# The low halves of two parts of z on VectorE, and unit 10's scores in PSUM banks 2 and 3, in a fused attention and mixer kernel

## The chip, the cores and the metric

The kernel runs on one core of a Trainium2 chip. The metric is the device time of one execution in microseconds; several executions are timed and the median is given. A separate execution is recorded by the hardware profiler.

## The reference

Three stages follow each other on 4 batches of 576 tokens with 512 channels. Only the first two bear on this change.

```python
# 1: attention, 8 heads of 64; a window of 32, plain for half the heads, with dilation 4 for the others
scores = np.where(masks, q @ k.T / 8, -1e9)
x = softmax(scores) @ v                      # per batch 576 x 512
# 2: rotary token mixing and a channel layer
theta = x @ w_theta
zr, zi = x * np.cos(theta), x * np.sin(theta)
u = x + einsum('ts,bsd->btd', w_tok_r, zr) + einsum('ts,bsd->btd', w_tok_i, zi)
o = u + np.maximum(u @ w_ch, 0.0)
# 3: relu(o @ w_in) in two halves, one normalised, mixed over tokens and used as a gate, then @ w_out
```

## The kernel before, in words

**Precision by halves.** The matmuls of stages 2 and 3 take each operand as a high half (a cast to fp32r) and a low half (the value minus the high half). `product` (L921) issues three matmuls for each pair of tiles: high by high, high by low, low by high. So every operand needs a cast, mostly on ScalarE, and a subtraction, on VectorE or GpSimd, ahead of TensorE's use.

**One order for all engines.** A list called `order` (L242 to L290) is written out by hand. Each of the five engines walks the whole list and issues, in that order, the instructions that are its own; semaphores hold them back where data or a buffer isn't ready. So an instruction that waits also holds everything behind it on its engine. SyncE issues the loads: q and k (`load_qk`), v (`load_v`), and the weights (`load_w`), the latter into a ring of six staging buffers that `weight_ready` frees.

**Attention.** It goes in 24 units (6 for each batch). For unit i TensorE makes the scores (`score`, L865), VectorE takes the row maximum and subtracts it (`center`, L678), ScalarE takes the exponential, VectorE the sums and reciprocals (`sums`), GpSimd normalises (`normalise`, L449), TensorE transposes (`turn`, L893), ScalarE copies that back to SBUF (`probs_over`, L476), TensorE multiplies with v (`value`, L904), and ScalarE or, for units 6 to 9, VectorE copies the heads into xT (`heads_over`, L700). Scores fill two PSUM banks: 0 and 1, or 5 and 6 for odd units before unit 10 (`scores_at`, L172). The transposes use banks 2 and 3 (`TURNED`), the values bank 4. EARLY is 10: units 0 to 9 are scored ahead of batch 0's mixing, unit 10 behind its first part.

**Mixing of batch 0.** x is handled in five tiles of tokens (the last has 64 tokens). For each, `tile` makes theta, `angle` and `sines` make cosine and sine, and `rotate` (L727, VectorE) multiplies them with the transposed x; the result stays in `trig`. Then `split` makes the high half of that part (`z_hi`, L536, ScalarE) and the low half (`z_lo`, L460, GpSimd; for the last batch L740, VectorE). In batch 0 part j has the two planes of tile j, cosine and sine, 128x1024, but part 4 has one plane of 128x512. The part's low half counts up `z_lo_ready`. The weights w_tok come in nine chunks; GpSimd makes their low halves too (`weight_lo`, L454), one at each `weigh("tok", ...)` in the list.

`front(s)` (L957, TensorE) adds part s into the first two blocks of the mixed result, in PSUM banks 0 and 1. It waits for the low halves of that part and of its chunks of w_tok. The blocks are complete after front(4). Then `residual` (L745, VectorE) adds each to xT and counts up `u_ready`, which frees the bank. The six other blocks of batch 0 are made by `mix` (L970), between the attention units from 10 on.

Around the change the list reads (L253 to L262):

```python
order += [("tile", 0, 4), ("rotate", 0, 3), ("split", 0, 3), ("front", 1)] + weigh("tok", 8)
order += drain(12) + [("rotate", 0, 4), ("split", 0, 4)]
order += [("front", 2)] + drain(13) + [("front", 3)] + [("front", 4)]
order += [("mix", 0, j) for j in range(FRONT)]
```

Here drain(12) gives the transposes of unit 9 and the values of unit 8, drain(13) the values of unit 9. The first two mix entries are only the residuals. Behind them come score 10, mix 2, score 11, mix 3, score 12, the transposes of unit 10, score 13. score(10) is made in banks 0 and 1 and waits until both residuals have read them (L875).

Of the kernel before, what the change touches and what calls it, by code (L numbers as in the profile page):

```python
# [4 lines left out]
B, H, S, D = 4, 8, 576, 64  # L5
# [24 lines left out]
FULL = S // P  # L30
# [51 lines left out]
def build(nc, qk_d, v_d, near_d, mask_d, ident_d, w_d, out_d):  # L82
# [10 lines left out]
    with keep:  # L93
# [3 lines left out]
        def sem(name):  # L97
            return keep.enter_context(nc.semaphore(name))
# [67 lines left out]
        SCORES, EARLY_SCORES, TURNED, VALUES = 0, 5, 2, 4  # L166
        EARLY = 10
# [2 lines left out]
        SPARE = RING[-1]  # L170

        def scores_at(i):  # L172
            return EARLY_SCORES if i % 2 and i < EARLY else SCORES

        def values_at(t):
# [12 lines left out]
        scored, max_ready, centered_ready, exp_ready, sum_ready, den_ready, rden_ready, probs_ready, probs_turned, probsT_ready = (  # L188
            sem(n) for n in ("scored", "max_ready", "centered_ready", "exp_ready", "sum_ready", "den_ready", "rden_ready",
                             "probs_ready", "probs_turned", "probsT_ready"))  # L190
# [3 lines left out]
        whole_ready, turns_ready, abs_ready, trig_ready, z_ready, z_hi_ready, z_lo_ready = (  # L194
            sem(n) for n in ("whole_ready", "turns_ready", "abs_ready", "trig_ready", "z_ready", "z_hi_ready", "z_lo_ready"))
# [18 lines left out]
        def flow(what, upto):  # L214
            made = []
            upto = min(upto, reached[follows[what]] if what in follows else NU)
            for k in range(reached[what], upto):
                made.append((what, k))
                if what in ("score", "value") and k + SLOTS < NU:
                    made.append(("load_qk" if what == "score" else "load_v", k + SLOTS))  # L220
            reached[what] = max(reached[what], upto)
            return made

        def drain(i):

            return flow("turn", i - TURN_LAG + 1) + flow("norm", i) + flow("value", i - LAG + 1)
# [5 lines left out]
        def weigh(name, *which, ahead=STAGES):  # L232

            made = []
            for w in which or range(pieces[name]):
                j = chunk_of[name][w]
                made.append(("weight", j))
                if ahead and j + ahead < len(CHUNKS):
                    made.append(("load_w", j + ahead))
            return made  # L240

        order = [("load_qk", 0), ("load_qk", 1), ("load_qk", 2), ("load_v", 0), ("load_mask",), ("load_v", 1)]  # L242
# [8 lines left out]
        order += [("tile", 0, 2)] + drain(11) + [("rotate", 0, 1), ("split", 0, 1)] + weigh("tok", 6)  # L251
        order += [("tile", 0, 3), ("rotate", 0, 2), ("split", 0, 2), ("front", 0)] + weigh("tok", 7)
        order += [("tile", 0, 4), ("rotate", 0, 3), ("split", 0, 3), ("front", 1)] + weigh("tok", 8)  # L253
        order += drain(12) + [("rotate", 0, 4), ("split", 0, 4)]
        order += [("front", 2)] + drain(13) + [("front", 3)] + [("front", 4)]
        order += [("mix", 0, j) for j in range(FRONT)]
        at = EARLY
# [129 lines left out]
        def splits(b, c):  # L387

            return (b - 1) * KD + NS + c + 1 if b else NS

        def split_part(p, b, j):
            return p[:, :, column(j)] if b else z_planes(p, j)

        def split_at(b, j):
            return (b - 1) * KD + NS + j if b else j
# [51 lines left out]
        @block.gpsimd  # L447
        def _(pool):
            def normalise(t):  # L449
                pool.wait_ge(rden_ready, t + 1)  # L450
                nc.gpsimd.tensor_tensor(probs[:, t % RP], probs[:, t % RP], rden[:, t % 2, :, None].to_broadcast([P, NJ, TK]),  # L451
                                        ALU.mult).then_inc(probs_ready, 1)

            def weight_lo(j):  # L454
                name, src, hi, lo = staged(j)
                nth = chunk_of[name].index(j)
                pool.wait_ge(w_hi_ready[name], nth + 1)
                nc.gpsimd.tensor_tensor(lo, src, hi.bitcast(f32), ALU.subtract).then_inc(weight_ready[name], 1)

            def z_lo(b, j):  # L460
                pool.wait_ge(z_hi_ready, split_at(b, j) + 1)
                nc.gpsimd.tensor_tensor(split_part(z[1], b, j), split_part(trig, b, j), split_part(z[0], b, j).bitcast(f32),  # L462
                                        ALU.subtract).then_inc(z_lo_ready, 1)

            for what, *key in order:
                if what == "norm":
                    normalise(key[0])
                if what == "weight" and CHUNKS[key[0]][0] != "in":
                    weight_lo(key[0])
                if what == "split" and key[0] < B - 1:  # L470
                    z_lo(*key)


# [203 lines left out]
        def _(dve):  # L677
# [60 lines left out]
                nc.vector.tensor_tensor(xs[1][:, n % XS], src, xs[0][:, n % XS].bitcast(f32), ALU.subtract).then_inc(xs_lo_ready, 1)  # L738

            def z_lo(b, j):  # L740
                dve.wait_ge(z_hi_ready, split_at(b, j) + 1)
                nc.vector.tensor_tensor(split_part(z[1], b, j), split_part(trig, b, j), split_part(z[0], b, j).bitcast(f32),
                                        ALU.subtract).then_inc(z_lo_ready, 1)
# [82 lines left out]
            for what, *key in order:  # L826
                if what == "score":
                    center(key[0])
                if what == "norm":
                    sums(key[0])  # L830
                if what == "value" and key[0] in ON_DVE:
                    heads_over(key[0])
                if what == "x":
                    x_lo(key[0] * NS + key[1])
                if what == "tile":
                    b, s = key
                    angle(b * NS + s)
                    if s + XS < NS:
                        x_lo(b * NS + s + XS)
                if what == "rotate":  # L840
                    rotate(key[0] * NS + key[1])
                if what == "split" and key[0] == B - 1:
                    z_lo(*key)
                if what == "mix":
                    residual(*key)
                if what == "weight" and CHUNKS[key[0]][0] == "in":
                    weight_lo(key[0])
                if what == "otail":
                    otail_lo(key[0])
                if what == "u":  # L850
                    lo_of(u, *key, u_hi_ready, u_lo_ready)
                if what == "channel":
                    channel(key[0])
                if what == "o":
                    for n in range(2):
                        lo_of(o, key[0], n, o_hi_ready, o_lo_ready)
                if what == "up":
                    up(key[0])
                if what == "spatial":
                    gate(key[0])  # L860
# [3 lines left out]
        def _(pe):  # L864
            def score(i):  # L865
                slot, at = i % SLOTS, scores_at(i)
                queries = qk[:, slot, 0:QW].rearrange("p (c q) -> p c q", c=PAIRS)
                keys = qk[:, slot, QW:QW + KW].rearrange("p (c k) -> p c k", c=PAIRS)
                first = MASK_AT[i % GB]
                if i == UNITS:  # L870
                    pe.wait_ge(mask_in, 16)
                before = max((j for j in range(i) if scores_at(j) == at), default=None)
                if before is not None:
                    pe.wait_ge(centered_ready, before + 1)
                if i == EARLY:  # L875
                    pe.wait_ge(u_ready, FRONT)
                hides = near[:, P + first * TK:P + first * TK + SW] if first < NEAR else mask[:, (first - NEAR) * TK:(first - NEAR) * TK + SW]
                for c in range(PAIRS):
                    for e in range(2):
                        half = slice(e * D, (e + 1) * D)  # L880
                        nc.tensor.matmul(psum[c * TQ:(c + 1) * TQ, at + e, 0:SW], near[half, e * D:(e + 1) * D], hides[half],  # L881
                                         start=True, stop=False)
                pe.wait_ge(qk_in[slot], 16 * (i // SLOTS + 1))
                for t in range(UT):
                    for c in range(PAIRS):
                        for e in range(2):
                            half = slice(e * D, (e + 1) * D)
                            last = nc.tensor.matmul(psum[c * TQ:(c + 1) * TQ, at + e, t * TK:(t + 1) * TK],  # L888
                                                    queries[half, c, t * TQ:(t + 1) * TQ], keys[half, c, t * TQ:t * TQ + TK],
                                                    start=False, stop=(t == UT - 1))  # L890
                last.then_inc(scored, 1)
# [238 lines left out]
```

## Time and profile before

| | us |
|---|---|
| Median of 3 timed runs | 524.15 |
| Lowest and highest | 524.01, 525.47 |
| The profiled execution, whole | 527.51 |
| Its span in the profile | 525.7 |
| TensorE busy in it | 511.1 (97%) |
| VectorE, ScalarE, GpSimd busy | 273.6, 227.9, 96.7 |

The profiled execution is longer than the timed ones; times read from its trace are compared with its own span. In the rows PE is TensorE's matmuls, PEld its weight loads, DVE VectorE, ACT ScalarE, POOL GpSimd and SP SyncE. A timeline row gives the start and the length in us, the engine, the kernel's line, the operation, what it writes and reads, and in brackets how long the engine was idle before it and what released it. L924 to L926 are the three matmuls of `product`. A duration includes the time that an instruction is held up after it started.

### The profile page before, as it was taken

The page shows a single profiled execution, that of the slowest core. Times are in us where ns is not written, and L with a number is a line of the kernel's source. Part 1 is how long each engine was busy: PE and PEld are TensorE (multiplying, and loading weights), DVE is VectorE, ACT ScalarE, POOL GpSimd, SP SyncE. Part 2 cuts the span into 40 slices and gives each one's busy share as a digit, 9 for nine tenths or more (in the row PEclk, how much of TensorE's full clock was granted, in tenths as well). Part 3 has the DMA queues.
Part 4 walks back from the last instruction along what each step waited for, and adds up shares of the span by engine and source line. Part 5 has one row for each costly group of instructions (what it writes and reads, how often), then busy time and mean ns, then how long its engine had stood idle before and what let it go on. Part 6 is the DMA issues. An engine that isn't in the chain of part 4 may idle for free.

```text
span 525.7 us, 10135 instructions
## 1 busy us (share of the span) xinstructions
PE 511.1 (97%) x4281; PEld 462.6 (88%) x4281; DVE 273.6 (52%) x507; ACT 227.9 (43%) x401; POOL 96.7 (18%) x67
## 2 busy tenths in 40 slices
PE   8879989999999999999999999999999999999996
PEld 4658888889988999899999899898998989989995
DVE  5877547668665514567216726156261462806260
ACT  3776814648452645564016552314223036224221
POOL 1665922008300370305005000000000000000000
PEclk9979999999999999999999999999999999999999
DMA  8996244113400100202004000200002000020002
GB/s 265 312 265 162 82 132 140 37 39 129 123 14 0 46 25 1 80 2 81 1 1 153 24 1 0 81 2 0 1 1 99 2 2 0 1 82 0 1 8 93
DMA packets 14285, 32.73 MB, mean 62 GB/s; under 512 B 1696, under 2 KB 2080, under 8 KB 14240
## 3 DMA queue, kind: packets, MB, share of 16 engines
q1 hardware_dynamic: 13952, 31.79, 20.2%
q8 instruction: 34, 0.56, 0.4%
q10 hardware_dynamic: 288, 0.30, 0.2%
q14 instruction: 11, 0.09, 0.1%
HBM read 27.36 MB, written 4.72 MB: 61 GB/s over the span
## 4 chain that ended last, share of the span: by engine, by line
PE 92%; DVE 3%; DMA 2%; POOL 2%; ACT 1%; issue 0%; DVEq 0%
PE psum L924 27%; PE psum L925 26%; PE psum L926 26%; PE psum L916 3%; PE psum L901 2%; PE psum L888 2%; DMA vv<-v_dram 2%; PE psum L954 2%; PE psum L1010 2%; DVE probs L687 1%; DVE rowmax L683 1%; PE psum L881 1%; POOL z_lo L462 1%; PE psum L1027 1%; POOL probs L451 1%; PE psum L1044 1%
## 5 line engine op out<-in xcount | busy, mean ns | idle before, releaser
L924 PE MATMUL psum<-w_tok_hi,z_hi 128*128 128x288 f32 x288 | 87.3, 303 | 1.1 <-POOL z_lo L462 1.1
L925 PE MATMUL psum<-w_tok_lo,z_hi 128*128 128x288 f32 x288 | 84.8, 295 | 0.0
L926 PE MATMUL psum<-w_tok_hi,z_lo 128*128 128x288 f32 x288 | 84.8, 294 | 0.0
L924 PEld LDWEIGHTS psum<-w_tok_hi,z_hi 128*128 128x128 f32 x288 | 54.0, 188 | 2.5 <-issue 1.4
L925 PEld LDWEIGHTS psum<-w_tok_lo,z_hi 128*128 128x128 f32 x288 | 54.1, 188 | 0.0
L926 PEld LDWEIGHTS psum<-w_tok_hi,z_lo 128*128 128x128 f32 x288 | 54.0, 188 | 0.0
L462 POOL TENSOR_TENSOR z_lo<-trig,z_hi 128x1152 fp32r<-128x1152 f32 (+2 forms) x13 | 32.2, 2473 | 59.4 <-ACT z_hi L540 59.3
L749 DVE TENSOR_TENSOR xT<-psum,xT 128x288 f32<-128x288 f32 x32 | 14.5, 454 | 50.2 <-PE psum L926 50.2
L924 PE MATMUL psum<-w_sp_hi,vn_hi 128*128 128x288 f32 x128 | 38.5, 301 | 0.0
L925 PE MATMUL psum<-w_sp_lo,vn_hi 128*128 128x288 f32 x128 | 37.7, 295 | 0.0
L925 PE MATMUL psum<-o_lo,w_in_hi 128*128 128x288 f32 x128 | 37.7, 295 | 0.0
L926 PE MATMUL psum<-u_hi,w_ch_lo 128*128 128x288 f32 x128 | 37.7, 294 | 0.0
L925 PE MATMUL psum<-u_lo,w_ch_hi 128*128 128x288 f32 x128 | 37.7, 294 | 0.0
L924 PE MATMUL psum<-o_hi,w_in_hi 128*128 128x288 f32 x128 | 37.7, 294 | 0.0
L924 PE MATMUL psum<-u_hi,w_ch_hi 128*128 128x288 f32 x128 | 37.7, 294 | 0.0
L926 PE MATMUL psum<-o_hi,w_in_lo 128*128 128x288 f32 x128 | 37.7, 294 | 0.0
L926 PE MATMUL psum<-w_sp_hi,vn_lo 128*128 128x288 f32 x128 | 37.7, 294 | 0.0
L451 POOL TENSOR_TENSOR probs<-probs,rden 128x576 f32<-128x576 f32 x24 | 27.6, 1149 | 52.6 <-DVE rden L698 52.6
L810 DVE TENSOR_TENSOR psum<-psum,bias 128x288 f32<-128x288 f32 x32 | 14.9, 466 | 40.4 <-PE psum L926 40.4
L924 PE MATMUL psum<-w_theta_hi,xs_hi 128*128 128x512 f32 x80 | 32.8, 410 | 0.0
L926 PE MATMUL psum<-w_theta_hi,xs_lo 128*128 128x512 f32 x80 | 31.6, 395 | 0.0
L925 PE MATMUL psum<-w_theta_lo,xs_hi 128*128 128x512 f32 x80 | 31.5, 394 | 0.0
(147 smaller groups left out, 1228.2 us busy)
## 6 DMA issues: line engine op xcount, KB each, us to landing
qk<-qk_dram SPq DMA_DIRECT2D x24, 416.0 KB, 4.5
vv<-v_dram SPq DMA_DIRECT2D x24, 288.0 KB, 4.3
stage<-w_dram SPq DMA_DIRECT2D x20, 256.0 KB, 3.0
out_dram<-result SPq DMA_DIRECT2D x16, 256.0 KB, 2.0
stage<-w_dram SPq DMA_DIRECT2D x14, 288.0 KB, 6.5
out_dram<-result SPq DMA_DIRECT2D x4, 128.0 KB, 2.3
bias<-w_dram SPq DMA_DIRECT2D x1, 288.0 KB, 2.9
near<-near_dram ACTq DMA_DIRECT2D x1, 224.0 KB, 3.9
```

The source lines that it names most:

```text
L451: nc.gpsimd.tensor_tensor(probs[:, t % RP], probs[:, t % RP], rden[:, t % 2, :, None].to_broadcast([P, NJ, TK]), ALU.mult).then_inc(probs_ ...
L462: nc.gpsimd.tensor_tensor(split_part(z[1], b, j), split_part(trig, b, j), split_part(z[0], b, j).bitcast(f32), ALU.subtract).then_inc(z_lo ...
L749: nc.vector.tensor_tensor(xT[:, c, b, tokens(n)], bank(("mix", k))[:, 0:HALF], xT[:, c, b, tokens(n)], ALU.add).then_inc(u_ready, 1)
L810: nc.vector.tensor_tensor(mixed_v, mixed_v, bias[:, tokens(n)], ALU.add).then_inc(biased, 1)
L888: last = nc.tensor.matmul(psum[c * TQ:(c + 1) * TQ, at + e, t * TK:(t + 1) * TK], queries[half, c, t * TQ:(t + 1) * TQ], keys[half, c, t * ...
L901: last = nc.tensor.transpose(psum[0:TK, TURNED + e, k * P:(k + 1) * P], probs[:, t % RP, j, :], ident[:, :])
L916: last = nc.tensor.matmul(psum[e * D:(e + 1) * D, values_at(t), c * UQ + k * TQ:c * UQ + (k + 1) * TQ], values[:, k, 2 * c + e, :], probsT ...
L924: nc.tensor.matmul(out, sh, mh, start=(first and i == 0), stop=False)
L925: nc.tensor.matmul(out, sh, ml, start=False, stop=False)
L926: last = nc.tensor.matmul(out, sl, mh, start=False, stop=(final and i == len(steps) - 1))
L954: last = nc.tensor.transpose(out[:, column(c)], src, ident[:, :])
L1010: nc.tensor.matmul(outs_n[c + h], vtail[i][half, (b + h) % 2, column(c + h)], W["sp"][j][half, FULL, tokens(n)], start=(which == 0), stop= ...
```

## The change

In batch 0 the low halves of parts 3 and 4 are made by VectorE instead of GpSimd. On VectorE both stand behind rotate(4) in the list (a new entry, `split_lo`), part 4's behind the entry that casts its high half. The casts on ScalarE stay where they are. VectorE's z_lo in batch 0 first waits until j parts before it are complete (`z_lo_ready` at least j). The scores of unit 10 go into banks 2 and 3, behind a wait for ScalarE's copy of unit 9 from there; the wait for the two residuals moves from score(10) to score(11), which uses banks 0 and 1.

```diff
--- before.py
+++ after.py
@@ -170,6 +170,8 @@
         SPARE = RING[-1]
 
         def scores_at(i):
+            if i == EARLY:
+                return TURNED
             return EARLY_SCORES if i % 2 and i < EARLY else SCORES
 
         def values_at(t):
@@ -251,7 +253,7 @@
         order += [("tile", 0, 2)] + drain(11) + [("rotate", 0, 1), ("split", 0, 1)] + weigh("tok", 6)
         order += [("tile", 0, 3), ("rotate", 0, 2), ("split", 0, 2), ("front", 0)] + weigh("tok", 7)
         order += [("tile", 0, 4), ("rotate", 0, 3), ("split", 0, 3), ("front", 1)] + weigh("tok", 8)
-        order += drain(12) + [("rotate", 0, 4), ("split", 0, 4)]
+        order += drain(12) + [("rotate", 0, 4), ("split_lo", 0, 3), ("split", 0, 4), ("split_lo", 0, 4)]
         order += [("front", 2)] + drain(13) + [("front", 3)] + [("front", 4)]
         order += [("mix", 0, j) for j in range(FRONT)]
         at = EARLY
@@ -388,6 +390,10 @@
 
             return (b - 1) * KD + NS + c + 1 if b else NS
 
+        def z_lo_on_dve(b, j):
+
+            return b == B - 1 or (b == 0 and j >= FULL - 1)
+
         def split_part(p, b, j):
             return p[:, :, column(j)] if b else z_planes(p, j)
 
@@ -467,7 +473,7 @@
                     normalise(key[0])
                 if what == "weight" and CHUNKS[key[0]][0] != "in":
                     weight_lo(key[0])
-                if what == "split" and key[0] < B - 1:
+                if what == "split" and not z_lo_on_dve(*key):
                     z_lo(*key)
 
 
@@ -738,6 +744,8 @@
                 nc.vector.tensor_tensor(xs[1][:, n % XS], src, xs[0][:, n % XS].bitcast(f32), ALU.subtract).then_inc(xs_lo_ready, 1)
 
             def z_lo(b, j):
+                if b == 0:
+                    dve.wait_ge(z_lo_ready, j)
                 dve.wait_ge(z_hi_ready, split_at(b, j) + 1)
                 nc.vector.tensor_tensor(split_part(z[1], b, j), split_part(trig, b, j), split_part(z[0], b, j).bitcast(f32),
                                         ALU.subtract).then_inc(z_lo_ready, 1)
@@ -839,7 +847,7 @@
                         x_lo(b * NS + s + XS)
                 if what == "rotate":
                     rotate(key[0] * NS + key[1])
-                if what == "split" and key[0] == B - 1:
+                if what == "split" and key[0] == B - 1 or what == "split_lo":
                     z_lo(*key)
                 if what == "mix":
                     residual(*key)
@@ -873,6 +881,8 @@
                 if before is not None:
                     pe.wait_ge(centered_ready, before + 1)
                 if i == EARLY:
+                    pe.wait_ge(probsT_ready, EARLY)
+                if i == EARLY + 1:
                     pe.wait_ge(u_ready, FRONT)
                 hides = near[:, P + first * TK:P + first * TK + SW] if first < NEAR else mask[:, (first - NEAR) * TK:(first - NEAR) * TK + SW]
                 for c in range(PAIRS):
```

## Rows read from the trace of the kernel before

**Rows 1.** The page: busy us, share of the span, instructions.

```profile
PE 511.1 (97%) x4281; PEld 462.6 (88%) x4281; DVE 273.6 (52%) x507; ACT 227.9 (43%) x401; POOL 96.7 (18%) x67
```

**Rows 2.** TensorE's waits, whole run: engine, line <- releaser: us, times, longest.

```profile
PE psum L924 <- POOL z_lo L462: 1.1, 2, 0.8
...
PE psum L881 <- DVE probs L687: 0.9, 1, 0.9
PE psum L881 <- DVE xT L749: 0.6, 1, 0.6
```

**Rows 3.** TensorE's timeline, 64 to 70 us: start, us, instruction, idle before it.

```profile
64.12 0.92 PE L916 MATMUL psum<-probsT,vv 96*64 96x64 f32 x24
65.36 0.37 PE L924 MATMUL psum<-w_tok_hi,z_hi 128*128 128x288 f32 x1 [0.32 <-POOL z_lo L462]
...
66.89 0.29 PE L926 MATMUL psum<-w_tok_hi,z_lo 128*128 128x288 f32 x1
67.97 0.37 PE L924 MATMUL psum<-w_tok_hi,z_hi 128*128 128x288 f32 x1 [0.78 <-POOL z_lo L462]
...
68.71 0.29 PE L926 MATMUL psum<-w_tok_hi,z_lo 128*128 128x288 f32 x1
69.64 0.32 PE L881 MATMUL psum<-mask,near 64*64 64x288 bf16 x4 [0.64 <-DVE xT L749]
```

**Rows 4.** GpSimd's timeline in the same stretch.

```profile
62.84 2.38 POOL L462 TENSOR_TENSOR z_lo<-trig,z_hi 128x1024 fp32r<-128x1024 f32 x1 [0.51 <-ACT z_hi L540]
65.17 1.42 POOL L458 TENSOR_TENSOR w_tok_lo<-stage,w_tok_hi 128x576 fp32r<-128x576 f32 x1
66.55 1.27 POOL L462 TENSOR_TENSOR z_lo<-trig,z_hi 128x512 fp32r<-128x512 f32 x1
```

**Rows 5.** ScalarE's timeline in the same stretch.

```profile
61.73 1.03 ACT L540 CAST z_hi<-trig 128x1024 fp32r<-128x1024 f32 x1
62.66 0.66 ACT L551 CAST w_tok_hi<-stage 128x576 fp32r<-128x576 f32 x1
63.24 0.79 ACT L480 COPY probsT<-psum 96x768 f32<-96x768 f32 x1
63.93 0.61 ACT L540 CAST z_hi<-trig 128x512 fp32r<-128x512 f32 x1
```

**Rows 6.** VectorE's timeline in the same stretch.

```profile
62.62 0.69 DVE L732 TENSOR_TENSOR trig<-psum,trig 128x512 f32<-128x512 f32 x1
65.08 0.56 DVE L706 COPY xT<-psum 128x384 f32<-128x384 f32 x1 [1.77 <-PE psum L916]
68.64 0.86 DVE L749 TENSOR_TENSOR xT<-psum,xT 128x288 f32<-128x288 f32 x2 [3.00 <-PE psum L926]
```

**Rows 7.** VectorE and GpSimd in batch 3's split, timeline, 236 to 241 us.

```profile
236.64 1.35 DVE L742 TENSOR_TENSOR z_lo<-trig,z_hi 128x1152 fp32r<-128x1152 f32 x1
...
237.25 1.89 POOL L458 TENSOR_TENSOR w_out_lo<-stage,w_out_hi 128x512 fp32r<-128x512 f32 x1 [19.53 <-ACT w_out_hi L551]
...
237.91 2.45 DVE L742 TENSOR_TENSOR z_lo<-trig,z_hi 128x1152 fp32r<-128x1152 f32 x1
```

**Rows 8.** Windows: busy us (count) PE, PEld, DVE, ACT, POOL; granted clock, DMA, GB/s.

```profile
33.00:41.00 8.00, 7.62 (x55) 5.11 (x55) 5.63 (x10) 7.01 (x12) 5.07 (x4) 0.57 1.04 262
65.00:70.00 5.00, 3.26 (x36) 2.83 (x38) 1.42 (x3) 0.84 (x1) 2.82 (x3) 1.00 0.45 141
```

**Rows 9.** TensorE's timeline, 73 to 91 us: steps from one kind to the next.

```profile
73.91 0.29 PE L926 MATMUL psum<-w_tok_hi,z_lo 128*128 128x288 f32 x1
74.14 0.32 PE L881 MATMUL psum<-mask,near 64*64 64x288 bf16 x4
...
81.17 0.32 PE L881 MATMUL psum<-near 64*64 64x288 bf16 x4 [0.89 <-DVE probs L687]
...
89.56 0.92 PE L916 MATMUL psum<-probsT,vv 96*64 96x64 f32 x24
90.40 0.40 PE L924 MATMUL psum<-w_tok_hi,z_hi 128*128 128x288 f32 x1
```

## The prediction, made before the changed kernel was run

> **What bounds the kernel now.** I read four views, in this order. First the page's busy times: TensorE is busy 511.1 of the 525.7 us span, and no other engine comes near [rows 1]. So only time in which TensorE stands still, or work that it does in addition, can move the end. Second, the list of what TensorE waited for over the whole run: three of its entries lie behind the first 46 us and belong to the region that the diff touches, 1.1 us for the low halves of z that GpSimd makes (two waits, the longer 0.8), 0.6 us for the residual that VectorE writes (xT, L749), and a wait of 0.9 us for the centering of scores (L687) [rows 2]. The list's other entries lie ahead of 46 us, and none lies behind 82. Third, TensorE's timeline between 64 and 70 us shows where the first two sit [rows 3]: value(9) at 64.12, front(3) at 65.36 behind an idle 0.32, front(4) at 67.97 behind 0.78, and score(10) at 69.64 behind 0.64. Fourth, the other engines in the same stretch [rows 4 to 6]. On GpSimd three instructions stand in a row without a gap: the low half of z part 3 (62.84 to 65.22), the low half of the last w_tok chunk (65.17 to 66.59), the low half of z part 4 (66.55 to 67.82). That queue sets front(3) and front(4): each starts 0.14 to 0.15 us after the end of its part. VectorE meanwhile is nearly idle: rotate(4) ends at 63.31, one copy of heads runs at 65.08, then the residuals at 68.64.
>
> **The change, part by part.** I follow the new order in time; nothing ahead of rotate(4) is touched, so until 62.6 us I keep the rows as they are.
>
> 1. *z part 3 on VectorE.* Its high half is cast by ScalarE from 61.73 to 62.76 [rows 5], and the wait that is new (z_lo_ready at least 3) asks for part 2, which GpSimd has behind it when it starts part 3 at 62.84 today. So only VectorE's queue decides. An instruction follows its predecessor there with a start 0.08 before the recorded end (236.64 plus 1.35 is 237.99, the next starts at 237.91) [rows 7], so part 3 starts at 62.62 + 0.69 - 0.08 = 63.23 [rows 6]. The same subtraction at 128x1152 took 1.35 us there; at 1024 columns, in proportion, 1.20. It ends at 64.43. Bounds: 1.20 alone, 2.7 if it is held up behind GpSimd (the first rival).
>
> 2. *The last w_tok chunk on GpSimd.* With z part 3 gone from its queue it is released by ScalarE's cast, which ends at 62.66 + 0.66 = 63.32; GpSimd starts 0.08 behind such an end (62.76 to 62.84), so 63.40 [rows 4, 5]. But it meets VectorE's subtraction, which began 0.17 us earlier. The trace has that meeting: VectorE's z_lo began at 236.64, GpSimd's w_out_lo at 237.25, and the latter ran until 239.14, 1.15 us past the end of the former; VectorE's next z_lo, begun at 237.91, ended only at 240.36, 1.22 us past GpSimd's end, though the first needed 1.35 [rows 7]. So the two take turns, whole instruction by whole instruction, each overlapping the other by 0.13 or so. Here: w_tok_lo, 1.42 alone [rows 4], ends at 64.43 + 1.42 - 0.05 or so = 65.8 (without overlap 65.85). Today it ends at 66.59, so this gate on front(4), and the weight load queued behind it on SP with two loads of v and one of qk, comes 0.8 us earlier.
>
> 3. *z part 4 on VectorE.* ScalarE has the high half at 63.93 + 0.61 = 64.54 [rows 5]. By then GpSimd holds the turn, so this one ends 0.69 - 0.13 = 0.56 us past 65.8, at 66.36; 66.5 without overlap. I take 0.69 for 512 columns from rotate(4), of the same size on the same engine [rows 6].
>
> 4. *What is queued behind these on VectorE.* The heads of unit 9 (65.08 today) move to about 66.3 to 66.9. They release value(10), which stands behind score(11), at 74.14 today, so this costs nothing; without that cover it would cost 1.2 us. The residuals need front(4) and come at about 67.3, behind the copy. The centering of unit 10 follows them.
>
> 5. *front(3).* value(9) is gated by ScalarE's copy of probsT, 63.24 + 0.79 = 64.03, and stays at 64.12 [rows 3, 5]. A product starts 0.84 us behind the start of a value step (89.56 to 90.40) [rows 9], so front(3) can start at 64.96. Part 3 plus 0.14 is 64.57: ready 0.4 us ahead. Gain so far 65.36 - 64.96 = 0.40.
>
> 6. *front(4).* Behind front(3) with no gap: 64.96 + (66.89 - 65.36) + 0.13 = 66.62. Part 4 plus 0.14 gives 66.50, without overlap 66.65. So it just fits, with 0.1 us to spare, and at worst costs 0.03. Gain so far 67.97 - 66.62 = 1.35.
>
> 7. *score(10) into banks 2 and 3.* It no longer waits for the two residuals, which empty banks 0 and 1; its new wait asks for the copy of unit 9 out of banks 2 and 3, over at 64.03. The step from a last product to a score is 0.23 us (73.91 to 74.14) [rows 9]. So 66.62 + (68.71 - 67.97) + 0.23 = 67.59, against 69.64: gain 2.05 us in all. The residual wait goes to score(11), which stands behind mix(2) and starts at 74.14, 4.6 us past the end of both residuals (68.64 + 0.86) [rows 6, 9]. I cost it at zero. turn(10), the next writer of banks 2 and 3, waits for the normalised unit 10 already, which includes its centering.
>
> 8. *Behind it.* Every producer that TensorE waits for later is itself released by TensorE, so it moves along. The wait of 0.89 at 81.17 [rows 9] is between score(12) and the centering of the same unit in the same banks, which the edit leaves: it stays, moved by 2 us.
>
> The sum is -2.05 us. The profiled execution took 527.51 us with a span of 525.7, so its like should be 525.5 and 523.65. The median of the timed runs is 524.15, 3.4 below the profiled one; I take the same difference from it: 522.1.
>
> The taking of turns in step 2 is a rule of the Trainium skill too (SBUF — State Buffer, section on its two separate sides): VectorE and GpSimd share one port pair as an exclusive lock, and whichever starts first keeps it for the whole instruction. By that rule, without any overlap, part 4 would come at 66.54 and front(4) at 66.68 in place of 66.62, a sum of -1.99. The trace agrees, but for its 0.13 us. It speaks against the change in one way, the next rival.
>
> **Rivals.** *GpSimd gets the turn first* (chance 0.14). VectorE leads by only 0.17 us. If the w_tok chunk goes first it ends at 63.40 + 1.42 = 64.82, part 3 at 64.82 + 1.20 - 0.13 = 65.89, front(3) starts at 66.03, later than today, front(4) at 67.69, score(10) at 68.66. Gain 0.98, time 523.2. For it: the small lead. Against it: both starts hang on TensorE's own steps near 58 to 62 us, so the lead should be steady. The same page's section on who interferes with whom says that issue order decides who blocks; the rows with VectorE first agree.
>
> *The gain is given back later* (0.14). Something behind 70 us that isn't released by TensorE, such as SP's loads, comes late once TensorE is 2 us ahead. For it: SP's queue is in order. Against: no load is named among the waits behind 46 us [rows 2], and the loads of v and qk are released by TensorE's own steps. Time 523.0 to 524.2.
>
> *TensorE's clock falls* (0.05). Between 33 and 41 us the granted clock was 0.57 on the mean, mostly the lower of its levels, 1.2 GHz [rows 8]; at a steady 1.00 that stretch would have been up to 8 x 0.43 = 3.4 us shorter. If the new order brings a second such stretch, in the front pass or the scores behind it, the time is 522.1 + 3.4 = 525.5, slower than before. It decides from 2.05 us of lost clock on. Against it: with 3.26 busy us of 5 between 65 and 70 the clock stayed at 1.00 [rows 8], and there will be less idle time there than now.
>
> *More than forecast* (0.03): unprofiled runs may have wider gaps here than the profiled one. Time near 521.
>
> **How the numbers follow.** The forecast has the remaining 0.64, its own range 521.6 to 522.7 (repeats scatter from 524.01 to 525.47 about 524.15). About 0.3% or 1.6 us is what a measurement of this kernel can tell from no change; the forecast clears that by only 0.4 us, so I leave a few hundredths of it on the other side. Faster: 0.59 of the forecast and 0.03 of the larger gain, 0.62. Within 0.3%: 0.05 of the forecast, the first two rivals but for 0.01, and 0.01 of the clock, 0.33. Slower: 0.04 of the clock and 0.01 of a bad give-back, 0.05. The range 521.4 to 523.9 holds the forecast, GpSimd first, and most of the give-back; left out are the clock, the full give-back and the largest gain, about 0.15.
>
> **What would show it.** In the profile after: z_lo on VectorE at about 63.2 (1.2 us) and 64.4 (recorded up to 1.9 us, since it waits for its turn); w_tok_lo on GpSimd recorded with some 2.4 us from 63.4; front(3) near 64.96, front(4) near 66.62, score(10) near 67.6, none with more than 0.1 us of idle time; the 1.1 and 0.6 gone from TensorE's waits, the 0.9 still there near 79.1; the end near 523.65. GpSimd first would show as a first z_lo on VectorE of over 2.4 us and front(3) at 66.0. I would be wrong if a new wait stood at front(4) or score(11), if score(10) started at 67.6 and the end was still near 525.7, or if the granted clock in 60 to 80 us was under 1.00.

## The result, and the profile of the changed kernel

The changed kernel took 522.46 us (median of 15 runs; one of them, 829.33 us at a mean granted clock of 0.56, is an outlier, and the others lie between 521.07 and 524.25). The kernel before, timed beside it, took 524.71 us (15 runs, 523.89 to 526.91). The ratio is 0.9948, with a 95% interval of 0.9930 to 0.9965. The forecast was 522.1 us and faster, against a median of 524.15 then known: a gain of 2.05 us, where the two medians now show 2.25. That the two agree so well is in part luck, since each median also depends on how many of its executions ran at full clock (below).

The profiled span is 520.3 us against 525.7, and that is 5.4 us, far more than the edit can give. So the first thing to read is where the two executions part. These are rows of TensorE's timeline in the changed kernel (start, length, instruction):

```profile
57.30 0.92 PE L926 MATMUL psum<-probsT,vv 96*64 96x64 f32 x24
...
60.49 0.92 PE L926 MATMUL psum<-probsT,vv 96*64 96x64 f32 x24
61.34 0.40 PE L934 MATMUL psum<-w_tok_hi,z_hi 128*128 128x288 f32 x1
...
62.90 0.30 PE L936 MATMUL psum<-w_tok_hi,z_lo 128*128 128x288 f32 x1
63.03 0.29 PE L934 MATMUL psum<-w_tok_hi,z_hi 128*128 128x288 f32 x1
...
63.92 0.32 PE L891 MATMUL psum<-mask,near 64*64 64x288 bf16 x4
...
68.42 0.32 PE L891 MATMUL psum<-mask,near 64*64 64x288 bf16 x4
...
75.45 0.32 PE L891 MATMUL psum<-near 64*64 64x288 bf16 x4 [0.89 <-DVE probs L693]
```

value(8) starts at 57.30 us. In the kernel before it starts at 60.93; this is its row, as value(9)'s in [rows 3]:

```profile
60.93 0.92 PE L916 MATMUL psum<-probsT,vv 96*64 96x64 f32 x24
```

So 3.63 us of the difference lie ahead of everything that the edit touches. I therefore measure from value(8) on, and add 3.63 to a time of this profile to set it beside [rows 3]. Then front(3) is at 64.97 (61.34), front(4) at 66.66 (63.03), score(10) at 67.55 (63.92), none with idle time ahead of it. From value(8) to score(10) it takes 6.62 us; before it was 69.64 - 60.93 = 8.71. The gain in the region is 2.09 us. The other engines in the same stretch, VectorE first, then GpSimd, then ScalarE:

```profile
59.03 0.67 DVE L738 TENSOR_TENSOR trig<-psum,trig 128x512 f32<-128x512 f32 x1
59.63 1.19 DVE L750 TENSOR_TENSOR z_lo<-trig,z_hi 128x1024 fp32r<-128x1024 f32 x1
61.01 1.65 DVE L750 TENSOR_TENSOR z_lo<-trig,z_hi 128x512 fp32r<-128x512 f32 x1 [0.20 <-ACT z_hi L546]
62.58 0.55 DVE L712 COPY xT<-psum 128x384 f32<-128x384 f32 x1
63.63 0.86 DVE L757 TENSOR_TENSOR xT<-psum,xT 128x288 f32<-128x288 f32 x2 [0.50 <-PE psum L936]
```

```profile
57.51 1.44 POOL L464 TENSOR_TENSOR w_tok_lo<-stage,w_tok_hi 128x576 fp32r<-128x576 f32 x1
59.78 2.33 POOL L464 TENSOR_TENSOR w_tok_lo<-stage,w_tok_hi 128x576 fp32r<-128x576 f32 x1 [0.83 <-ACT w_tok_hi L557]
```

```profile
59.04 0.67 ACT L557 CAST w_tok_hi<-stage 128x576 fp32r<-128x576 f32 x1
...
60.30 0.62 ACT L546 CAST z_hi<-trig 128x512 fp32r<-128x512 f32 x1
```

The reader is to see three things. VectorE's first z_lo begins 0.15 us ahead of GpSimd's w_tok_lo and takes 1.19 us (it takes 1.22 in a kernel below in which GpSimd has nothing to do), while w_tok_lo is recorded with 2.33 instead of 1.42 [rows 4]: it was held up until the first was nearly done. The second z_lo, 128x512, is recorded with 1.65 us though it needs 0.69 (the same kernel below): it was held up until about the end of w_tok_lo at 62.11, and ended 0.55 us past it. And rotate(4), one input of which is in PSUM, is not part of this: in the kernel before it took its 0.69 us while GpSimd's z_lo ran beside it [rows 4, 6]. The heads of unit 9 come behind both, at 62.58.

TensorE's waits of the changed kernel, whole run (engine, line, releaser: us, times, longest):

```profile
PE psum L911 <- POOL probs L457: 4.4, 6, 1.5
PE psum L926 <- DMA vv<-v_dram: 1.4, 1, 1.4
...
PE psum L891 <- DVE probs L693: 0.9, 1, 0.9
...
PE psum L934 <- DVE otail_lo L781: 0.2, 1, 0.2
```

The entries of [rows 2] for z_lo and for xT are gone, the one for the centering is still there with 0.9. One is new: 0.2 us for otail_lo. It sits at 286.75 us, in the third stage:

```profile
286.13 0.39 PE L936 MATMUL psum<-w_in_hi,o_lo 128*128 128x512 f32 x1
286.75 0.47 PE L934 MATMUL psum<-w_in_hi,otail_hi 128*128 128x512 f32 x1 [0.23 <-DVE otail_lo L781]
```

From score(10) to the end of the span it takes 456.38 us here and took 456.06 before. So 0.3 us of the 2.09 are missing again at the end, and most of that is this wait.

And the 3.63 us ahead of value(8)? The windows of the changed kernel (busy us of PE, PEld, DVE, ACT, POOL, then the granted clock, DMA, GB/s) show it against [rows 8]:

```profile
33.00:41.00 8.00, 6.95 (x52) 5.42 (x53) 7.36 (x12) 6.75 (x13) 6.19 (x5) 1.00 1.04 262
65.00:70.00 5.00, 5.00 (x61) 4.72 (x60) 2.47 (x4) 0.69 (x1) 0.00 (x0) 1.00 0.49 147
```

The stretch from 33 to 41 us, 0.57 in the first profile, ran at 1.00 here. Not all of the 3.63 is the clock's: by the same working as in the prediction, 8 x 0.43 is 3.4 us at most, and waits for loads ahead of value(8) differ between executions too. In the seven profiles with 1.00 in that stretch value(8) starts between 56.95 and 58.72 us, in the four with 0.57 or 0.61 between 60.35 and 61.48.

### The profile page after: what moved, and what is told of

It is laid out like the page before. It is cut to its first block, busy times and chain, and to the rows that moved or that the text cites. A ratio compares the mean times of both kernels' runs of the same rounds, so it can differ in the third digit from the quotient of the medians.

```text
span 520.3 us, 10137 instructions
## 1 busy us (share of the span) xinstructions
PE 506.8 (97%) x4281; PEld 460.0 (88%) x4281; DVE 277.0 (53%) x509; ACT 228.0 (44%) x401; POOL 94.8 (18%) x65
## 4 chain that ended last, share of the span: by engine, by line
PE 92%; DVE 3%; DMA 2%; POOL 1%; ACT 0%; issue 0%; DVEq 0%; ACTq 0%
PE psum L934 28%; PE psum L936 27%; PE psum L935 27%; PE psum L926 3%; PE psum L911 2%; PE psum L898 2%; PE psum L964 2%; DMA vv<-v_dram 2%; PE psum L1020 2%; DVE probs L693 1%; DVE rowmax L689 1%; PE psum L891 1%; DMA near<-near_dram 1%; DVE u_lo L768 1%; POOL probs L457 1%; DVE den L698 0%
## 5 line engine op out<-in xcount | busy, mean ns | idle before, releaser
L468 POOL TENSOR_TENSOR z_lo<-trig,z_hi 128x1152 fp32r<-128x1152 f32 (+1 forms) x11 | 28.6, 2599 | 58.9 <-ACT z_hi L546 58.8
```

## The experiments

Each kernel was also timed beside the kernel before, and each was profiled. A ratio resolves no more than about 0.25%, so the verdicts rest on the trace: the time from the start of value(8) to the start of score(10), that from there to the end of the span, and the wait for otail_lo. Every timed execution came with its mean granted clock, and within one kernel the time goes with it: of 102 executions of the kernel before, the 41 with at least 0.999 have a median of 523.99 us, the 32 with 0.995 or less 527.33. So the last column compares executions with at least 0.999 alone. The kernels were timed in groups, on different chips, and the kernel before, at that clock, had 524.17 us beside the four kernels from z_lo alone to GpSimd first (19 executions), 523.74 beside the second profiles, no meeting and the paired scores (16), and 523.82 beside the last four (5). Where a few tenths of a us matter, a kernel is compared below with the one timed beside it.

| kernel | value(8) to score(10) | score(10) to end | wait for otail_lo | ratio to before (95%) | median at clock 0.999 or more (executions) |
|---|---|---|---|---|---|
| before | 8.71 | 456.06 | none | | 523.99 (41) |
| before, second profile | 8.71 | 456.11 | none | 1.0007 (0.9980 to 1.0035) | in the row above |
| changed | 6.62 | 456.38 | 0.23 | 0.9948 (0.9930 to 0.9965) | 522.07 (13) |
| changed, second profile | 6.64 | 456.28 | 0.28 | 0.9975 (0.9949 to 1.0000) | in the row above |
| z_lo alone | 7.34 | 456.35 | 0.31 | 0.9972 (0.9952 to 0.9993) | 522.87 (7) |
| banks alone | 7.99 | 456.55 | 0.49 | 0.9984 (0.9960 to 1.0008) | 523.38 (6) |
| part 4 alone, with banks | 7.32 | 456.40 | 0.40 | 0.9964 (0.9943 to 0.9986) | 522.73 (9) |
| GpSimd first | 7.91 | 456.64 | 0.58 | 0.9987 (0.9962 to 1.0012) | 523.13 (6) |
| no meeting | 6.63 | 456.47 | 0.46 | 0.9944 (0.9918 to 0.9971) | 521.42 (5) |
| scores 10 and 11 paired | 6.63 | 455.32 | 0.43 | 0.9959 (0.9933 to 0.9985) | 521.00 (5) |
| before, tail fourth | 8.70 | 455.69 | none | 0.9984 (0.9957 to 1.0010) | 523.46 (5) |
| changed, tail fourth | 6.63 | 455.75 | none | 0.9936 (0.9909 to 0.9963) | 522.20 (6) |
| best | 6.47 | 454.59 | none | 0.9899 (0.9860 to 0.9938) | 519.87 (4) |
| best, with filler | 6.46 | 454.57 | none | 0.9891 (0.9854 to 0.9928) | 520.49 (3) |

### Each half of the change by itself

The first kernel leaves `scores_at` and score(10)'s wait as they were:

```diff
 def scores_at(i):
-    if i == EARLY:
-        return TURNED
...
 if i == EARLY:
-    pe.wait_ge(probsT_ready, EARLY)
-if i == EARLY + 1:
     pe.wait_ge(u_ready, FRONT)
```

> Only the low halves of parts 3 and 4 on VectorE; score(10) stays in banks 0 and 1 behind the residuals. I measure from the start of value(8) to the start of score(10): 8.71 us before, 6.62 changed. Theory (the two parts of the change add up): front(4) starts 1.35 us sooner, score(10) again 1.67 us behind it, so 7.36 and a whole time 1.35 us (0.26%) under before. Rival (the residuals become later too, since the copy of unit 9's heads now stands in front of them on VectorE): over 7.6.

Measured: 7.34 us, and front(4) to score(10) with the old idle time of 0.64. The residuals aren't delayed by the heads in front of them. The second kernel is the one before with only the two edits above:

> Only unit 10's scores into banks 2 and 3; all low halves of batch 0 on GpSimd as before. Theory: front(3) and front(4) wait 0.32 and 0.78 us as before, score(10) follows 0.97 us behind the start of front(4) instead of 1.67, so 8.01 us from value(8) to score(10) and 0.70 us (0.13%) under before. Rival (score(11) then waits for the residuals in its place): an idle time of some 0.6 us ahead of score(11) and no gain in the whole.

Measured: 7.99 us, front(3) and front(4) with 0.31 and 0.78 us of idle time, and nothing ahead of score(11). The two halves give 1.37 and 0.72 us, together the 2.09 of the change: they add up. The executions at full clock agree, with 1.30 and 0.79 us under the 524.17 of the kernel before beside them; the changed kernel had 2.06 in its own group (523.74 - 521.68, the latter of three executions).

### Who gets the turn

Two kernels change the order in which VectorE and GpSimd meet. In the first GpSimd keeps part 3:

```diff
-return b == B - 1 or (b == 0 and j >= FULL - 1)
+return b == B - 1 or (b == 0 and j >= FULL)
-("rotate", 0, 4), ("split_lo", 0, 3), ("split", 0, 4)
+("rotate", 0, 4), ("split", 0, 4)
```

> Part 3's low half stays on GpSimd, part 4's goes to VectorE; the new banks stay. Theory (GpSimd and VectorE take turns by whole instructions): front(3) as before with its 0.32 us idle; part 4 and the last w_tok chunk follow one another, in either order, and both are done about 1.9 to 2.0 us behind the end of part 3, so front(4) starts near 67.25 on the old scale and value(8) to score(10) takes 7.29 us. If VectorE gets the turn, GpSimd's w_tok_lo is recorded with about 2.0 us and VectorE's z_lo with about 1.2; if GpSimd keeps it, w_tok_lo has 1.42 and z_lo about 2.5. Rival (both can run side by side): both done by 66.6, front(4) directly behind front(3) and 7.02 us.

Measured: 7.32 us. GpSimd's w_tok_lo started 0.08 us ahead of VectorE's z_lo and kept its 1.43 us. These are the two rows of that kernel, GpSimd's and VectorE's:

```profile
61.52 1.43 POOL L464 TENSOR_TENSOR w_tok_lo<-stage,w_tok_hi 128x576 fp32r<-128x576 f32 x1
```

```profile
61.60 1.90 DVE L750 TENSOR_TENSOR z_lo<-trig,z_hi 128x512 fp32r<-128x512 f32 x1 [1.95 <-POOL z_lo L468]
```

z_lo ends at 63.50, 0.55 us past w_tok_lo's end at 62.95. I had put z_lo at about 2.5 us for this case and it has 1.90, since its wait for the count of parts held it until GpSimd had finished part 3; the sum isn't touched by that. The rival, both side by side, falls. The second kernel makes the prediction's rival happen:

```diff
 if b == 0:
     dve.wait_ge(z_lo_ready, j)
+    dve.wait_ge(weight_ready["tok"], pieces["tok"])
```

> The changed kernel, but VectorE's first low half in batch 0 waits until GpSimd has done the last w_tok chunk: the rival of the prediction, made to happen. Theory: w_tok_lo 1.42 us from about 63.4 on the old scale, part 3's low half 1.2 us behind it, front(3) near 66.2, score(10) near 68.85, value(8) to score(10) 7.9 us, the whole 1.3 us (0.25%) over the changed kernel. Rival (the lead of VectorE is of no account): 6.62 us and no difference.

Measured: 7.91 us, with 1.24 us of idle time ahead of front(3):

```profile
60.15 0.92 PE L927 MATMUL psum<-probsT,vv 96*64 96x64 f32 x24
62.31 0.37 PE L935 MATMUL psum<-w_tok_hi,z_hi 128*128 128x288 f32 x1 [1.24 <-DVE z_lo L751]
...
64.86 0.32 PE L892 MATMUL psum<-mask,near 64*64 64x288 bf16 x4
```

That is 1.29 us worse than the changed kernel in the region. By the executions at full clock it gains 1.04 us on the kernel before beside it (524.17 - 523.13), against the 2.06 of the changed kernel. Of the 0.80 us that are left in the region the new banks alone give 0.72, so moving the low halves brings almost nothing in this order. Giving VectorE these parts is worth its gain only while VectorE starts first; its lead was 0.15 and 0.19 us in the two profiles of the changed kernel (59.63 against 59.78, and 59.28 against 59.47).

The third takes the meeting away: the last w_tok chunk's low half goes to VectorE too.

```diff
-("split_lo", 0, 3), ("split", 0, 4), ("split_lo", 0, 4)
+("split_lo", 0, 3), ("chunk_lo", chunk_of["tok"][8]), ("split", 0, 4), ("split_lo", 0, 4)
 # gpsimd
-if what == "weight" and CHUNKS[key[0]][0] != "in":
+if what == "weight" and CHUNKS[key[0]][0] != "in" and key[0] != chunk_of["tok"][8]:
 # vector
+if what == "chunk_lo":
+    dve.wait_ge(weight_ready["tok"], 8)
-if what == "weight" and CHUNKS[key[0]][0] == "in":
+if what == "weight" and CHUNKS[key[0]][0] == "in" or what == "chunk_lo":
```

> The changed kernel, with the low half of the last w_tok chunk on VectorE as well, between parts 3 and 4, so that GpSimd has nothing to do there. Theory (in the changed kernel part 4 is ready just ahead of front(4), so the turns cost nothing): value(8) to score(10) stays at 6.62 us, VectorE's three subtractions have about 1.2, 0.77 and 0.69 us, the whole time is that of the changed kernel. Rival (the meeting does delay front(4)): 0.1 us or more less than 6.62.

Measured: 6.63 us, and on VectorE 1.22, 0.76 and 0.69 us, so part 4 is complete at 65.36 with front(4) only at about 66.3:

```profile
62.88 1.22 DVE L750 TENSOR_TENSOR z_lo<-trig,z_hi 128x1024 fp32r<-128x1024 f32 x1
64.00 0.76 DVE L764 TENSOR_TENSOR w_tok_lo<-stage,w_tok_hi 128x576 fp32r<-128x576 f32 x1
64.67 0.69 DVE L750 TENSOR_TENSOR z_lo<-trig,z_hi 128x512 fp32r<-128x512 f32 x1
```

The region is as long as with the meeting. So the meeting costs nothing in the changed kernel, as the step on front(4) has it. The last column has 521.42 us (5 executions), and the changed kernel 521.68 (3) in the same group: no gain can be told there either.

### Two executions more

> The kernel before, unchanged, for a second profile. The two profiles in hand differ by 5.4 us of span, of which the region of the change has 2.1. Theory: most of the rest is the stretch of lower clock between 33 and 41 us in the first profile, which belongs to the execution and not to the kernel; a second profile of the same kernel has a granted clock of 1.00 there and a span of 522 to 523, or again the lower clock; the waits of 0.32, 0.78 and 0.64 us are in it all the same. Rival (the lower clock is the old kernel's own): the clock in 33 to 41 us is again 0.57 and the span 525 to 526.

Measured: the granted clock between 33 and 41 us was 0.61, the span 526.3. By the letter of what I wrote the rival has it (0.57 again, 525 to 526), though the theory allowed for it too; a second profile of one kernel couldn't decide. All fourteen profiles say more: the clock in that stretch was 0.57 in the first profile of the kernel before, 0.61 in this one and 0.79 with its tail tile moved, but also 0.57, 0.57, 0.79 and 0.81 in four kernels that have the edit or half of it (no meeting, paired, z_lo alone, best with filler), and 1.00 in the other seven. So the low stretch comes with the edit and without it. Of timed executions 41 in 102 of the kernel before and 13 in 25 of the changed one had a mean clock of 0.999 or more; whether the edit shifts that share at all can't be told from so few.

> The changed kernel once more, for its second profile. Theory: no idle time ahead of front(3), front(4) and score(10), 6.62 us from value(8) to score(10), whatever the clock in 33 to 41 us. Rival: another order of VectorE and GpSimd in this execution, with front(3) later.

Measured: 6.64 us, no idle time in the region, VectorE first again.

### Where a little is given back

The wait for otail_lo stood in all eight profiles of kernels with an edit up to here, and in neither of the kernel before. It ends a chain that loads start: seven loads of w_in and w_sp land, ScalarE casts, GpSimd subtracts (w_sp_lo, 7.0 us in a row), and VectorE's u_lo and otail_lo have to take turns with it. u_lo, for two instructions, is recorded with 3.38 us in the first profile of the kernel before and with 3.67 in that of the changed one, 4.01 where GpSimd goes first. One edit moves the tile that needs otail_lo one place back, in both kernels:

```diff
-for s in ((0, 1, FULL, *range(2, FULL)) if b % 2 == 0 else range(FULL))
+for s in ((0, 1, 2, FULL, *range(3, FULL)) if b % 2 == 0 else range(FULL))
```

> The kernel before, with the tile of tail tokens fourth instead of third among the v tiles of batches 0 and 2. In the eight profiles of kernels with an edit TensorE waited 0.2 to 0.6 us there for otail_lo, in the two of the kernel before it did not. Theory: the tile's low half is ready just about when TensorE comes, set by when weight loads land; one tile later it is free of that. For this kernel nothing changes: no wait before, none after, 456.1 us from score(10) to the end of the span as in both profiles of before. Rival (the order of tiles has a price of its own): more than 456.3 us.

> The changed kernel, with the tail tile fourth. Theory (0.2 to 0.3 us of the gain is given back at otail_lo): that wait is gone and score(10) to the end takes 456.1 us instead of 456.4 and 456.3. Rival (the lengthening is from elsewhere): the wait goes, the stretch stays at 456.3 or more.

Measured: 455.69 us for the kernel before and 455.75 for the changed one. Both expectations missed the level: the later tile gives 0.4 us in the kernel before as well, where no wait was listed. But the two kernels are now within 0.06 us of each other, where they were 0.2 to 0.3 apart. So the stretch was longer in the changed kernel because of the wait at that tile.

Does the edit itself make the chain late? These are w_sp_lo and u_lo in the kernel before, in the same with its tail tile moved, and in the changed kernel; score(10) starts at 69.64, 67.61 and 63.92 us in them:

```profile
281.98 7.00 POOL L458 TENSOR_TENSOR w_sp_lo<-stage,w_sp_hi 128x576 fp32r<-128x576 f32 x5 [37.97 <-ACT w_sp_hi L551]
280.35 7.01 POOL L458 TENSOR_TENSOR w_sp_lo<-stage,w_sp_hi 128x576 fp32r<-128x576 f32 x5 [38.49 <-ACT w_sp_hi L551]
276.51 7.01 POOL L464 TENSOR_TENSOR w_sp_lo<-stage,w_sp_hi 128x576 fp32r<-128x576 f32 x5 [38.24 <-ACT w_sp_hi L557]
```

```profile
288.09 3.38 DVE L760 TENSOR_TENSOR u_lo<-xT,u_hi 128x1152 fp32r<-128x1152 f32 x2 [0.79 <-ACT u_hi L559]
285.93 3.91 DVE L760 TENSOR_TENSOR u_lo<-xT,u_hi 128x1152 fp32r<-128x1152 f32 x2 [0.79 <-ACT u_hi L559]
282.34 3.67 DVE L768 TENSOR_TENSOR u_lo<-xT,u_hi 128x1152 fp32r<-128x1152 f32 x2 [0.79 <-ACT u_hi L565]
```

w_sp_lo starts 212.34, 212.74 and 212.59 us behind score(10). The order of the second kernel differs from that of the first only behind these rows, and its chain is later than that of the changed kernel. SyncE issues the seven loads 206.2 to 206.3 us behind score(10) in all of these; what differs is how long they and the casts take from there. Nor does the wait grow with the gain: it is 0.49 us with the banks alone, which gain 0.72, and 0.23 with the whole change. So the chain varies from one execution to the next by more than the edit can be seen to move it, and a give-back by the edit isn't shown.

### A version that beats both

Behind score(12) TensorE waits for the centering of the same unit, the 0.89 us of [rows 9]. With unit 10 in banks of its own, score(11) can follow at once:

```diff
-step(at) + [("mix", b, 2)] + step(at + 1) + [("mix", b, 3)] + step(at + 2) + step(at + 3)
+step(at) + step(at + 1) + [("mix", b, 2)] + step(at + 2) + [("mix", b, 3)] + step(at + 3)
```

> The changed kernel with score(11) directly behind score(10) and mix 2 and mix 3 one place later, so that a mix of 3.6 us stands between score(12) and score(13). Theory: the wait of 0.89 us ahead of score(13) goes, none takes its place, since the residuals end 0.3 us ahead of where score(11) would start; 0.9 us (0.17%) under the changed kernel. Rival: score(11) waits for the residuals or for the centering, or score(13)'s wait moves to score(14): no gain.

Measured: the wait is gone, and none has taken its place. These are score(10), the transposes of unit 10 and score(13):

```profile
66.98 0.32 PE L891 MATMUL psum<-mask,near 64*64 64x288 bf16 x4
...
76.64 0.82 PE L911 MATMUL psum<-ident,probs 128*96 128x128 f32 x6
77.38 0.32 PE L891 MATMUL psum<-near 64*64 64x288 bf16 x4
```

score(13) comes 10.40 us behind score(10) instead of 11.53, a gain of 1.13, more than the 0.89 listed: from the transposes to score(13) it took 1.75 us from start to start (73.70 to 75.45) and takes 0.74 now, 1.01 less, so the list had counted the wait only from the modelled end of the transposes. From score(10) to the end the kernel is 1.06 us under the changed one, and at full clock 0.68 (521.00 against 521.68 in the same group, 5 and 3 executions). The rival falls. The fuller version takes this, the tail tile fourth, and one entry moved, so that the last w_tok chunk is cast behind the copy of probsT:

```diff
-[("front", 1)] + weigh("tok", 8)
-order += drain(12) + [("rotate", 0, 4)
+[("front", 1)] + drain(12)
+order += weigh("tok", 8) + [("rotate", 0, 4)
```

> The changed kernel with three additions: scores 10 and 11 in a row, the tail tile fourth, and the last w_tok chunk's entry behind the transposes and values of units 9 and 8, so that ScalarE copies probsT of unit 9 ahead of that cast. Theory: value(9) starts 0.24 us sooner (no gap behind front(2)); front(4) then meets part 4's low half, which the turns put 6.1 us behind the start of value(8), so some 0.1 us of idle time; value(8) to score(10) 6.4 to 6.5 us, score(10) to the end 455.0 us, the whole 1.5 us (0.3%) under the changed kernel. Rival: the earlier values bring nothing, since the low halves set front(4): 6.62 us.

Measured: value(8) to score(10) 6.47 us, the rest 454.59, the ratio 0.9899 (0.9860 to 0.9938), the median 520.70 us of 6 runs against 525.84 of the kernel before beside it. At full clock it is 3.95 us (523.82 - 519.87), close to the 3.7 that the two stretches of the trace give; the medians are further apart because few executions of the kernel before ran at full clock in that group. It was timed with the kernel of the tail tile alone, which had 522.75.

> As best, with six of the matmuls that keep TensorE busy, on data that is not used, between the transposes of unit 7 and the values of unit 6. In five of ten profiles the granted clock was 0.57 to 0.79 between 33 and 41 us, and each time TensorE had waited 1.3 to 1.9 us for vv or an issue just before; in the other five at most 1.5. Theory (that idle time is what the lower clock follows): clock 1.00 from 33 to 41 us, the start of value(8) near 57 us instead of 60, and over many executions a median lower by the share of slow stretches, 1 to 2 us. Rival (the lower clock comes for another reason): clock low again in some stretch, and the time no better than best, or 0.3 us worse for the added work.

Measured: the granted clock was 0.81 in 33 to 41 us. But it fell ahead of the filler, and rose behind it; these are windows of that kernel (busy us of PE, PEld, DVE, ACT, POOL; then the granted clock, DMA, GB/s):

```profile
32.00:33.00 1.00, 0.61 (x13) 0.53 (x12) 0.97 (x2) 0.00 (x0) 0.29 (x1) 0.83 1.03 257
33.00:34.00 1.00, 1.00 (x7) 0.93 (x6) 0.36 (x2) 0.86 (x2) 0.52 (x1) 0.50 1.02 286
34.00:35.00 1.00, 0.78 (x4) 0.57 (x4) 0.26 (x1) 1.00 (x3) 0.63 (x1) 0.50 1.03 260
35.00:36.00 1.00, 1.00 (x3) 0.30 (x2) 1.00 (x2) 1.00 (x3) 0.00 (x0) 0.50 1.03 220
36.00:37.00 1.00, 1.00 (x16) 0.53 (x16) 0.45 (x3) 1.00 (x3) 0.40 (x1) 0.96 1.08 277
37.00:38.00 1.00, 1.00 (x21) 0.68 (x18) 0.44 (x1) 1.00 (x3) 1.00 (x2) 1.00 1.01 298
```

The fall comes before 33 us, the first filler matmul at 34.77. So the filler stood too late to prevent it. Nor is it shown to have shortened the stretch: the clock was back at 1.00 by 37 us, and not by 41 as in the paired kernel, but two kernels without it (z_lo alone, and the kernel before with its tail tile moved) had as short a stretch, with 0.79 on the mean. The best version itself speaks against my theory: it waited 1.78 us for vv at this place and kept 1.00. The times of the two, 0.9891 and 0.9899 to the kernel before, are the same within their intervals. The theory isn't borne out; what lowers the clock there in some executions stays open.

## Why the prediction was right, step by step

*z part 3 on VectorE*: forecast at 63.23 for 1.20 us; it started at 63.26 (59.63 + 3.63) for 1.19. *The chunk on GpSimd*: forecast 63.40 to 65.8; 63.41 to 65.74. *Part 4*: forecast ready at 66.36; 66.29 (62.66 + 3.63). *front(3), front(4), score(10)*: forecast 64.96, 66.62, 67.59; measured 64.97, 66.66, 67.55. *The heads of unit 9*: forecast 66.3, started 66.21, and nobody waited. *score(11)*: it took over the wait for the residuals at no cost, as the kernel with the banks alone shows too. The 0.9 us wait stayed, at 79.08 (75.45 + 3.63) for the 79.1 that I gave.

The step that doesn't hold as I wrote it is the last one, "behind it": that every producer that TensorE waits for later is released by TensorE, so that the gain is kept whole. otail_lo is not such a producer alone. The loads behind it are issued on TensorE's beat, 206.2 to 206.3 us behind score(10) in both kernels, but when the chain from them is done varies by some tenths of a us, and in both profiles of the changed kernel TensorE waited for it, with 0.2 to 0.3 us lost. That is the place of the rival "the gain is given back later", but not its mechanism: the loads were issued no later for TensorE being ahead, and in one profile without the edit the chain was later still. The sum is thus 2.09 - 0.3 = 1.8 us by the two first traces, and by the executions at full clock 1.92 (523.99 - 522.07), or 2.06 where both kernels were timed in one group, for the 2.05 forecast.

One sum of the prediction is slightly off: without overlap part 4 would be ready at 65.85 + 0.69 = 66.54, and with 0.14 more that is 66.68, so the worst case at front(4) was 0.06 us and not 0.03. With the overlap it came in time.

*GpSimd first* had a price of 0.98 us of gain left. Made to happen, it left 0.80, since VectorE started part 3 only 0.10 us past the end of w_tok_lo where I had let the two overlap by 0.13. It didn't occur by itself: in all seven profiles in which both engines came to this meeting unforced, VectorE was first, by 0.15 to 0.20 us in the five with the change's order. *The clock* was priced at 3.4 us. That size is right (3.63 us between the two first profiles, waits for loads included, and 3.34 between the executions of the kernel before at 0.999 or more and at 0.995 or less), and it is more than the change gives. But it isn't shown to be a matter of the edit: it came with the edit and without it, and between 56 and 80 us, where that rival had it fall, it was 1.00 in all fourteen profiles.

The Trainium skill's rule of the exclusive lock (SBUF — State Buffer, section on its two separate sides) is borne out in both orders, but for a small overlap: 2.33 us recorded for GpSimd's w_tok_lo where VectorE started first, 1.90 for VectorE's z_lo where GpSimd did. By that page of the Trainium skill the one that comes second is blocked for the whole instruction of the first; the rows have it end 0.55 us past the first's end instead of its own 0.69.

## What to carry to other kernels

When two engines share a queue of small steps ahead of TensorE, count them as one resource if their instructions hold each other up, and lay out their turns on paper from start times: which of them was first decided 1.3 us here, and the lead was 0.15 us. Move a buffer (here a pair of PSUM banks that stood empty) so that the wait falls on a step that has its cover anyway. And measure a small edit between two events close around it; spans of whole profiles differed by 5.4 us where the edit had 2.1. Before a new wait is put down to an edit, look whether it comes in executions without the edit too.

## What I had not expected of the hardware

The granted clock between 33 and 41 us was 0.57 to 0.81 on the mean in seven of fourteen profiles, though all kernels but the one with filler have the same work up to there. The two levels can be read in the six matmuls that fill time in every kernel. This is their row in the paired kernel, at the lower level of 1.2 GHz, and then in the changed one, at 2.4:

```profile
35.72 2.74 PE L1054 MATMUL psum<-near 128*128 128x512 bf16 x6
```

```profile
34.90 1.47 PE L1054 MATMUL psum<-near 128*128 128x512 bf16 x6
```

The whole of such a stretch goes with 3.3 to 3.6 us, more than the change gains. And a wait in the profile's list can be worth more than its figure, 1.13 us for 0.89.
